# Attention points in back-to-back groups on four PSUM banks, one bank for the relu input, and a reordered opening

**Profile.** One profiled execution on the slowest core, in us unless ns is written; L12 is line 12 of the kernel. 1 busy time (PEld: TensorE's weight loads), 2 busy tenths in 40 slices (PEclk: granted clock), 3 DMA queues, 4 the chain that ended last, 5 costly groups with the idle time before them and its releaser, 6 DMA issues.

```text
span 945.7 us, 22265 instructions
## 1 busy us (share of the span) xinstructions
PE 856.3 (91%) x9916; PEld 716.7 (76%) x9916; DVE 467.0 (49%) x641; ACT 324.7 (34%) x535; POOL 157.2 (17%) x114
## 2 busy tenths in 40 slices
PE   3055598999999999999999999999999999999996
PEld 3054487788877878788878887888888888888885
DVE  5985996884886288538831111213223232323221
ACT  3321243345434443443343345642121212221211
POOL 1000231232332132213222223330000000000000
PEclk9997798999999999999999999999999999999998
DMA  9415301451225132403230218002020202010001
GB/s 285 137 46 146 96 2 43 128 169 35 80 61 167 35 99 73 134 19 103 80 124 19 69 38 320 12 1 100 1 67 1 67 1 53 15 31 3 17 18 33
DMA packets 46384, 69.21 MB, mean 73 GB/s; under 512 B 4560, under 2 KB 29008, under 8 KB 45904
## 3 DMA queue, kind: packets, MB, share of 16 engines
q1 hardware_dynamic: 46288, 67.78, 24.0%
HBM read 48.89 MB, written 18.87 MB: 72 GB/s over the span
## 4 chain that ended last, share of the span: by engine, by line
PE 85%; DVE 6%; DMA 4%; issue 2%; SPq 1%; ACT 1%; POOL 1%; POOLq 0%; ACTq 0%; DVEq 0%
PE att L830 31%; PE hid L830 28%; PE acc L830 25%; DMA x_lo<-x_lo_scratch 2%; DVE gb L619 1%; POOL act_lo L434 1%; SPq L335 1%; DMA ka<-in_k_t 1%; DMA w_raw<-in_w 1%; DVE rw L662 1%; DVE tb L666 1%; DVE rw L691 1%; DMA x_lo_scratch<-y_lo 0%; DVE tt L712 0%; ACT act_hi L450 0%
## 5 line engine op out<-in xcount | busy, mean ns | idle before, releaser
L434 POOL TENSOR_TENSOR act_lo<-act,act_hi 128x512 fp32r<-128x512 f32 x96 | 136.6, 1423 | 383.7 <-ACT act_hi L450 383.7
L450 ACT ACTIVATE act_hi<-act 128x512 fp32r<-128x512 f32 x132 | 83.3, 631 | 247.8 <-DVE act L818 143.7
L830 PE MATMUL hid<-x_hi,w_in_hi 128*128 128x512 f32 x288 | 118.6, 412 | 13.3 <-DMA x_lo<-x_lo_scratch 13.3
L830 PE MATMUL acc<-act_hi,w_out_hi 128*128 128x512 f32 x288 | 117.1, 407 | 1.7 <-POOL act_lo L434 1.1
L830 PE MATMUL hid<-x_lo,w_in_hi 128*128 128x512 f32 x288 | 114.9, 399 | 0.0
L830 PE MATMUL hid<-x_hi,w_in_lo 128*128 128x512 f32 x288 | 114.5, 398 | 0.0
L830 PE MATMUL acc<-act_hi,w_out_lo 128*128 128x512 f32 x288 | 112.5, 391 | 0.0
L830 PE MATMUL acc<-act_lo,w_out_hi 128*128 128x512 f32 x288 | 112.4, 390 | 0.0
L818 DVE TENSOR_TENSOR act<-att,act 128x512 f32<-128x512 f32 x54 | 37.3, 692 | 141.7 <-PE att L830 141.7
L509 ACT ACTIVATE act<-hid 128x512 f32<-128x512 f32 x96 | 57.4, 597 | 140.1 <-PE hid L830 137.5
L830 PEld LDWEIGHTS hid<-x_hi,w_in_hi 128*128 128x128 f32 x288 | 55.5, 193 | 27.7 <-DMA x_lo<-x_lo_scratch 15.2
(11 more groups left out here) (115 smaller groups left out, 1461.4 us busy)
## 6 DMA issues: line engine op xcount, KB each, us to landing
kb<-in_k_t SPq DMA_DIRECT2D x24, 192.0 KB, 3.3
qb<-in_q_t SPq DMA_DIRECT2D x24, 192.0 KB, 3.4
bv<-in_v_tok SPq DMA_DIRECT2D x12, 384.0 KB, 3.1
kn<-in_k_tok SPq DMA_DIRECT2D x12, 384.0 KB, 3.3
x_hi_scratch<-y_hi SPq DMA_DIRECT2D x48, 96.0 KB, 2.5
x_lo_scratch<-y_lo SPq DMA_DIRECT2D x48, 96.0 KB, 2.2
x_hi<-x_hi_scratch SPq DMA_DIRECT2D x6, 768.0 KB, 4.4
x_lo<-x_lo_scratch SPq DMA_DIRECT2D x6, 768.0 KB, 6.0
```

Source lines behind the costliest of these rows:

```text
L434: nc.gpsimd.tensor_tensor(act_lo[:, i % 2, :], act[:, i % 2, :], act_hi[:, i % 2, :].bitcast(F32), ALU.subtract).then_inc(gl_set, 1)
L450: return nc.scalar.activation(dst, src, ACT.Copy, scale=scale)
L830: return nc.tensor.matmul(dst, lhsT, rhs, start=start, stop=stop)
```

**Old kernel.**

- time, median of 3: 945.91 us (944.47 to 946.11)
- profiled execution: 947.5 us, span 945.7 us
- TensorE busy: 856.3 us, 91%
- VectorE, ScalarE, GpSimd busy: 467.0, 324.7, 157.2 us
- mean granted TensorE clock: 0.977
- first H step starts: 105.29 us

**Reference program.**

```python
for t in range(S):
    y[:, :, t] = einsum('bhd,bhde->bhe', q[:, :, t], state)
    v_old = einsum('bhde,bhd->bhe', state, k_n[:, :, t])
    state = state + beta_t * einsum('bhd,bhe->bhde', k_n[:, :, t], v[:, :, t] - v_old)
x = y as [3072, 384]
x = maximum(x @ w_in, 0) ** 2 @ w_out                      # d_ff 2048
out = maximum(maximum(x @ w1, x @ w2), x @ w3) @ w_out2    # d_ff 768
```

**Change tried.** The diff, cut to its core:

- A round's points stand in eight groups, each run without a step between its points, at fixed places in the tile: X with the first K, and T with the second K and the root of the next round, go to steps 29 and 30 of the tile before; for the rest, six groups are placed after steps 0, 1, 6, 11, 15 and 20. In the first tile all eight have places of their own, from step 8 on.
- Points use four banks in two pairs, and wait for the point two before them. H steps share one bank, so each waits for the relu of the one before.
- R is issued inside Q, matmul by matmul, for all blocks but the first.
- In the opening, both key products of round 1 stand before the first result, and the root of round 1 behind the second block's values.
- x is loaded per strip, with a semaphore each, and for the first tile in two halves as the blocks are stored.
- The last layer's outputs are copied by ScalarE and VectorE in turn, as each accumulator ends, and stored one by one.

```diff
-        att = [ctx.enter_context(nc.psum_tensor(f"att{i}", [P, 512], F32)) for i in range(3)]
-        hid = [ctx.enter_context(nc.psum_tensor(f"hid{i}", [P, 512], F32)) for i in range(2)]
+        att = [ctx.enter_context(nc.psum_tensor(f"att{i}", [P, 512], F32)) for i in range(4)]
+        hid = ctx.enter_context(nc.psum_tensor("hid", [P, 512], F32))
...
         def chain(r):
             more = r + 1 < NR
-            out = [("X", r), ("T", r)]
-            if r:
-                out += [("K", 2 * r + 2), ("K", 2 * r + 3), ("root", r + 1)] if more else []
-                for s in (2 * r, 2 * r + 1):
-                    out += [("Q", s), ("R", s), ("V", s), ("Y", s), ("S", s)]
-                return out
-            return out + [("lo", 0), ("V", 0), ("K", 2), ("lo", 1), ("Y", 0), ("S", 0), ("Q", 1), ("R", 1), ("lo", 2),
-                          ("K", 3), ("root", 1), ("V", 1), ("Y", 1), ("S", 1)]
+            if r == 0:
+                return [[("X", 0), ("T", 0), ("K", 2), ("V", 0), ("K", 3), ("lo", 0), ("Y", 0), ("S", 0), ("lo", 1), ("Q", 1),
+                         ("R", 1), ("lo", 2), ("V", 1), ("root", 1), ("Y", 1), ("S", 1)]]
+            out = [[("X", r)] + [("K", 2 * r + 2)] * more, [("T", r)] + [("K", 2 * r + 3), ("root", r + 1)] * more]
+            for s in (2 * r, 2 * r + 1):
+                out += [[("Q", s), ("R", s)], [("V", s)], [("Y", s), ("S", s)]]
+            return out
         def feed(t):
             out = []
...
         ON_PE = ("K", "X", "T", "Q", "R", "V", "S", "Y")
-        def merged(steps, work, begin, end):
-            at, out = 0, []
-            total = sum(w[0] in ON_PE for w in work)
-            done = 0
-            for i, s in enumerate(steps):
-                out.append(s)
-                upto = total * (i + 1 - begin) // (end - begin) if i + 1 > begin else 0
-                while at < len(work) and (done < upto or i + 1 >= end):
-                    done += work[at][0] in ON_PE
-                    out.append(work[at])
-                    at += 1
-            return out + work[at:]
-        plan = [("K", 0), ("K", 1), ("root", 0), ("Q", 0)] + chain(0) + [("x", 0)]
+        def places(t):
+            at = {}
+            if t + 1 < NR:
+                groups = chain(t + 1)
+                spots = (8, 11, 14, 17, 19, 21, 24, 26) if t == 0 else (None, None, 0, 1, 6, 11, 15, 20)
+                at.update({i: w for i, w in zip(spots, groups) if i is not None})
+            if t + 2 < NR:
+                first = chain(t + 2)[:2]
+                at[29], at[30] = first
+            return at
+        plan = [("K", 0), ("K", 1), ("root", 0), ("Q", 0)] + chain(0)[0] + [("x", 0)]
         for t in range(NR):
-            steps = feed(t)
-            if t == 0:
-                for i, n in ((3, 3), (9, 4), (15, 5), (21, 6)):
-                    steps.insert(i, ("lo", n))
-            if t + 1 < NR:
-                begin, end = (16, 31) if t == 0 else (2, 27)
-                steps = merged(steps, chain(t + 1), begin, end) + [("x", t + 1)]
+            steps, at = feed(t), places(t)
+            extra = {1: [("lo", 3)], 8: [("lo", 4)], 14: [("lo", 5)], 20: [("lo", 6)]} if t == 0 else {}
             if t + 1 == NR:
-                for n in range(NW2):
-                    steps.insert(3 + 6 * n, ("weights2", n))
-                steps.append(("split", 0))
-            plan += steps + [("result", t)]
+                extra = {2 + 5 * n: [("weights2", n)] for n in range(NW2)}
+            for i, w in enumerate(steps):
+                plan += [w] + extra.get(i, []) + at.get(i, [])
+                if w == ("H", NF * t + NF - 1) and t + 1 < NR:
+                    plan.append(("x", t + 1))
+            if t + 1 == NR:
+                plan.append(("split", 0))
+            plan.append(("result", t))
...
-            BANKS[w] = (att[2 * i % 3], att[(2 * i + 1) % 3])
-            BEFORE[w] = (ring[i - 2] if i >= 2 else None, ring[i - 1] if i >= 1 else None)
+            BANKS[w] = (att[0], att[1]) if i % 2 == 0 else (att[2], att[3])
+            BEFORE[w] = ring[i - 2] if i >= 2 else None
...
+            def x_first(j):
+                sp.wait_ge(st_y, N_ST * (j + 1))
+                cols = slice(NG * P * j, NG * P * j + NG * P)
+                sp.dma_start(x_hi[:, :, cols].bitcast(F32), xh_v[:, :, cols]).then_inc(ld_x0, 16)
+                sp.dma_start(x_lo[:, :, cols].bitcast(F32), xl_v[:, :, cols]).then_inc(ld_x0, 16)
             def x_load(t):
                 sp.wait_ge(st_y, N_ST * 2 * (t + 1))
-                if t:
-                    sp.wait_ge(h_p, NF * t)
+                sp.wait_ge(h_p, NF * t)
                 cols = slice(t * TT_, t * TT_ + TT_)
-                sp.dma_start(x_hi[:, :, :].bitcast(F32), xh_v[:, :, cols]).then_inc(ld_x, 16)
-                sp.dma_start(x_lo[:, :, :].bitcast(F32), xl_v[:, :, cols]).then_inc(ld_x, 16)
+                for k in range(KM):
+                    sp.dma_start(x_hi[:, k, :].bitcast(F32), xh_v[:, k, cols]).then_inc(ld_x[k], 16)
+                    sp.dma_start(x_lo[:, k, :].bitcast(F32), xl_v[:, k, cols]).then_inc(ld_x[k], 16)
...
             def out_store(t):
-                sp.wait_ge(yo_set, t * NSUB + NSUB)
                 res = x_out[:, :].rearrange("p (s m) -> p s m", s=NSUB)
                 for s in range(NSUB):
+                    sp.wait_ge(yo_set[s % 2], NSUB // 2 * t + s // 2 + 1)
...
                 if what == "Q" and i == 0:
+                    pool.wait_ge(inv_step, 4)
...
-                nc.scalar.activation(r, hid[i % 2][:, :], ACT.Relu).then_inc(relu_set, 1)
+                nc.scalar.activation(r, hid[:, :], ACT.Relu).then_inc(relu_set, 1)
...
-                ae.wait_ge(acc2_p, NF2 * t + NF2)
                 if t:
                     ae.wait_ge(st_out, 16 * NSUB * NB * t)
                 else:
                     ae.wait_ge(st_x2, 16 * NR)
-                for s in range(NSUB):
-                    copy(x_out[:, DM * s:DM * s + DM], acc2[s][:, 0:DM]).then_inc(yo_set, 1)
-            hid2 = [att[0], att[1], att[2], hid[0]]
-            acc2 = [acc[0], acc[1], acc[2], hid[1]]
+                for s in range(0, NSUB, 2):
+                    ae.wait_ge(acc2_p, NSUB * (NF2 * t + NF2 - 1) + s + 1)
+                    copy(x_out[:, DM * s:DM * s + DM], acc2[s][:, 0:DM]).then_inc(yo_set[0], 1)
...
+            def output(t):
+                if t:
+                    ve.wait_ge(st_out, 16 * NSUB * NB * t)
+                else:
+                    ve.wait_ge(st_x2, 16 * NR)
+                for s in range(1, NSUB, 2):
+                    ve.wait_ge(acc2_p, NSUB * (NF2 * t + NF2 - 1) + s + 1)
+                    nc.vector.tensor_copy(x_out[:, DM * s:DM * s + DM], acc2[s][:, 0:DM]).then_inc(yo_set[1], 1)
...
             def free_banks(what, n):
-                older, newer = BEFORE[what, n]
-                for point, half in ((older, 1), (newer, 0)):
-                    if point:
-                        for signal, value in emptied(*point, half):
-                            pe.wait_ge(signal, value)
+                if BEFORE[what, n]:
+                    for signal, value in emptied(*BEFORE[what, n], 1):
+                        pe.wait_ge(signal, value)
...
+                if s == 0:
+                    pairs(point, kq_p)
+                    return
+                free_banks("R", s)
+                pe.wait_ge(s_set, 2 * s)
+                olds = BANKS["R", s]
+                def old_values(p, g, x):
+                    rows = side(x, 0, D)
+                    return mm(olds[g][side(x, g), D * p:D * p + D], kb[rows, g, p, :], st[rows, g, p, :])
+                last, last_old = {}, {}
+                for p in range(NP):
+                    for g in range(NG):
+                        for x in range(2):
+                            last[g, x] = point(p, g, x)
+                        for x in range(2):
+                            last_old[1 - g, x] = old_values(p, 1 - g, x)
+                for g in range(NG):
+                    for x in range(2):
+                        last[g, x].then_inc(kq_p, 1)
+                for g in (1, 0):
+                    for x in range(2):
+                        last_old[g, x].then_inc(ks_p, 1)
...
-                if f == 0:
-                    pe.wait_ge(ld_x, 32 * t + 32)
                 if i == 0:
+                    pe.wait_ge(ld_x0, 64)
                     pe.wait_ge(w_lo_set, KM)
-                if i >= 2:
-                    pe.wait_ge(relu_set, i - 1)
+                if i:
+                    pe.wait_ge(relu_set, i)
                 cols = slice(P * f, P * f + P)
                 for k in range(KM):
-                    last = split_product(hid[i % 2][:, :], w_in_hi[:, k, cols], w_in_lo[:, k, cols],
+                    if f == 0 and t:
+                        pe.wait_ge(ld_x[k], 32 * t)
```

(53 more changed lines are left out.)

**Predicted.** TensorE, busy 91% of the span, was taken as the bound. Opening -8, switching -10, interleaving -1, tail -2, single relu bank +4 and late inverse +4 summed to -13: 933 us, range 922 to 941.

**Effect.** New time over old: 1.0216, so slower.

The changed kernel takes 968.25 us (median of 4 runs, 967.71 to 970.08) against 946.01 us, the kernel before with a fourth run: slower, by a recorded ratio of 1.0216 (95% interval 1.0177 to 1.0256; the two medians by themselves give 1.0235). The forecast was 933 us, 922 to 941, faster. The profiled execution has a span of 965.9 us, 20.2 us more than before.

What follows compares the result with a forecast made beforehand.

Steps and rivals of the forecast that it cites:

- the first term: First tile, step 8: TensorE arrives some 20 us sooner and VectorE's inverse probably is not done, +4 us.
- its other case: Inverses late at steps 8 and 29, values behind them waiting: 10 + 10 + 5 x 2 us, 950 us; slower 0.06.
- One bank for the relu: First and last tile: hidden steps directly following each other wait for the relu, 4 x 0.9, about +4 us.
- The opening: Before the first tile's hidden step: root after the values copy and half of x loaded ahead, together -8 us.
- the wait for the copy of the values: Opening: the second block's result waits 7.83 us for ScalarE's copy behind the square root; the root now comes after.
- the load of x: Opening: the first hidden step waits 11.43 us, 7.88 for one load; half of x goes ahead, about -4 us.
- the wait for the key load: Opening: an early third key product must wait for its load, costing back about 3 us.
- The tail: End of the kernel: four copies in a row are split over two engines as banks finish, -2 us.
- six fewer interruptions: In the tiles: about 14 interruptions per tile become 8, in five chains, 30 x 0.32 = -10 us.
- Queries and old values together: Attention points: queries and old values interleaved, -1 us.

**Why the prediction was wrong.**

**The main cause.** The change asks for two VectorE inverses too early in the first tile. Round 1's first merge, X, was moved in that tile from behind step 14 to behind step 8 (steps counted from 0; the forecast took the old place for 16), and round 2's from the second tile to step 29 of the first. TensorE then waited 10.95 and 5.62 us for VectorE, and ran at half its clock behind each wait; the first tile grew from 100.4 to 130.7 us. With round 1's X behind step 13 and round 2's in the second tile, the later groups of these two rounds moved along and all else of the change kept, the kernel took 948.2 us instead of 968.3.

**The step that failed.** The forecast saw that TensorE would arrive before the inverse of round 1, and put this at 4 us without a working; for round 2's X at step 29 its sum had nothing. These terms were mis-sized: the two waits are 16.6 us, and with what follows them they are worth 20. The trace of the kernel before held what the first term needed. There the inverse's last transposition ended at 138.15 us (136.05 + 2.10) and X began at 138.88, 0.7 us later. With TensorE 20 us sooner, as forecast, and VectorE 8 us sooner, as the opening was forecast, the wait comes to 20 - 8 - 0.7, an estimate of 11 us. It was 10.95: TensorE came 16 us sooner, VectorE 4.3.

The second wait follows from a chain. In the plan the key products of round 2 stand with the merges of round 1, and VectorE's work on round 2 starts from them: in the change its gathers ran at 152.53 us, behind these merges, and its last transposition at 214.81, 62 us later. That is 4.4 us later than in the kernel before, while TensorE reached the X at 211.2 us. With round 1's X moved back alone, its wait fell to 1.3 us and that of round 2 rose from 5.6 to 18.0. The forecast had this wait only in its other case (10 us at step 8, 10 at step 29 and 2 in each of five tiles, 950 us), and gave any slower outcome 6 chances in 100. The mechanism of that case was right in the two waits, but its sum was not: with these 30 us in place of the 4, the forecast's own terms give 959 us.

**The clock.** The forecast counted no cost for it. In the stretch from 135 to 140 us, behind the first wait, the granted clock was 0.50, and from 145 us on 1.00. At the lower level the 128 matmuls of X took 3.63 us instead of 2.21, and the 64 of K 2.01 instead of 1.16. The Trainium skill ("TensorE: Matmul & The Clock Gate", section "What's actually happening") puts it so: "the default state is throttled, and activity releases the throttle." The trace agrees: the clock was low behind the wait and came back while TensorE worked. Over the whole run this weighs less than the waits: TensorE was busy for 856.4 us in the change and for 854.8 with both merges late.

**One bank for the relu.** The forecast gave 4 us for it, in the first and last tile. In the kernel before, with that one change, it cost 7.5 us, with waits in all six tiles. In the changed kernel the first and last tile wait as forecast, 0.7 us twice each. But at the start of the three tiles that have a square root ahead of them an H step waited 1.9 to 2.3 us, and once in the first tile 3.6, for a reason that the forecast missed: in ScalarE's order a square root that waited 6 us for VectorE's gathers stood ahead of the relu. With the root behind that relu on ScalarE alone, and both merges late, the relu waits fell from 9.5 to 4.1 us and the time from 948.2 to 943.7 us (as ratios to the kernel before, measured beside each, from 1.0012 to 0.9972).

**What was right.** The opening became 5.0 us shorter, where 8 were forecast: the wait for the copy of the values fell from 7.83 to 1.22 us as said, the load of x saved 3.1 us instead of 4, and the wait for the key load that came in was 2.7 us where 3 were forecast; two further new waits, for the previous state and for the right side of the values (2.4 and 2.3 us), were not. The tail became 2.7 us shorter, where 2 were forecast. A step behind a group of points takes 2.27 us instead of 2.04 in both kernels, so an interruption costs the 0.23 us of the old trace. The fourth tile has TensorE busy for 86.4 us instead of 91.0, at full clock in both kernels; two K points fewer of about 1.15 us explain 2.3 of the 4.6 and interleaving 0.5, which leaves some 1.8 us for six fewer interruptions, about as forecast. That saving over five tiles was not tried by itself. Queries and old values together took 3.0 us interleaved, in two points 2.08 and 1.15, some 0.2 us less per pair and 2 us for the ten, where 1 was forecast.

**The sum.** With the places and the root mended, the kernel is about 2.6 us faster than before (943.7 against 946.3), not 13. The profiles of these two, whose spans are 5.3 us apart (940.4 and 945.7), show where the rest went. The first H step starts 6.4 us sooner, what follows the sixth tile is 2.1 us shorter, and TensorE is busy 5.6 us less in the six tiles (519.9 against 525.4). Against this, its idle time in these tiles grew by 8.8 us (17.3 against 8.5). Of it the six waits behind the single bank, which pays for the fourth attention bank, are 4.1 us. The others are waits for which the profile shows no cause (6.7 us against 2.0), for loads of x (3.5 against 1.9) and for two X (2.5 against none), while some 4 us of other waits went. None of these was tried.

**What to carry to other kernels.**

Before a consumer is moved earlier, read when its producer ends on the other engine, and follow the producer's own chain: an earlier place pays only as far as the producer also moves, and a second consumer in the same stretch inherits the wait of the first. A buffer that is taken away turns another engine's order into a wait: look at what stands ahead of the instruction that frees it in that engine's queue, above all at instructions that wait themselves. And an idle time put into the middle of a busy TensorE stretch cost more here than its length: the X behind it took 3.63 us instead of 2.21.

**What the hardware showed.**

Behind a single wait of 5.62 us TensorE was at its lower clock, although it had been busy for all of 205 to 210 us: the X behind it took 3.63 us, as behind the wait of 10.95 us, against 2.21 us at the full clock, and the granted clock from 216 to 224 us was 0.50.

In the opening the view of the clock misleads. The X behind the wait of 37.4 us took 3.62 us, as at the lower clock, but the profile shows a granted clock of 1.00 there. The clock records in this trace begin only at 70.9 us; before that, 1.00 stands for no record. So the mean granted clock of the whole span (0.968 here, 0.977 before) counts that time as full clock and may be too high, and the length of a known group of matmuls was the better witness. Why the records begin so late is open.
